# Softmax denominators of an attention step carried through DRAM, with the division of x moved to GpSimd

## What was changed

The reciprocals no longer pass through TensorE. VectorE adds 1e-9 to the sums itself and takes the reciprocal; SyncE writes the 128x4 tile transposed to one of four 4x128 DRAM buffers (`scale_out`, 512 elements of four bytes), waits for it, and reads each row back onto the 64 partitions of its head (`scale_in`, two DMAs). ScalarE copies the undivided x from PSUM to `xT` (`act_x`), and GpSimd multiplies it there in SBUF by the landed scale, in the fourth iteration after the cell's own (`pool_scale`). The loops of SyncE and GpSimd run four iterations longer, and the mixes and some weight preparations are scheduled one to three steps later.

```diff
+        rows = [nc.dram_tensor(f"rows{i}", (4, P), F32).ap() for i in range(4)]
...
-        den, recip, scale_x = ab("den", [P, 2, 4]), [ab(f"recip{i}", [P, 4, D]) for i in range(2)], ab("scale_x", [P, HB])
+        den, scale_x = ab("den", [P, 4, 4]), [ab(f"scale_x{i}", [P, HB]) for i in range(4)]
...
-        MIX_AT, LOW_OF = (5, 6, 10, 11, 15, 16, 20, 21), {8: 0, 9: 1, 13: 2, 14: 3, 18: 4, 19: 5}
-        WEIGHTS_AFTER, WEIGHTS_AT, LOW_AT = (6, 14, 18), (7, 17, 22), (12, 23)
+        MIX_AT, LOW_OF = (7, 8, 12, 13, 17, 18, 22, 23), {10: 0, 11: 1, 15: 2, 16: 3, 20: 4, 21: 5}
+        WEIGHTS_AFTER, WEIGHTS_AT, LOW_AT = (6, 14, 18), (9, 19, 25), (14, 24)
...
+        def scale_out(sp, c):
+            sp.wait_ge(recip_done, c + 1)
+            if c >= 4:
+                sp.wait_ge(d_scale[c % 4], 32 * (c // 4))
+            sp.dma_start(rows[c % 4].rearrange("n q -> q n"), den[:, c % 4, :], allow_slow_non_contiguous=True).then_inc(d_rows[c % 4], 16)
+
+        def scale_in(sp, c):
+            sp.wait_ge(d_rows[c % 4], 16 * (c // 4 + 1))
+            if c >= 4:
+                sp.wait_ge(xT_done, c - 3)
+            for u in range(2):
+                row = rows[c % 4].rearrange("(j u) q -> u j q", u=2)[u]
+                sp.dma_start(scale_x[c % 4][u * D:(u + 1) * D, :].rearrange("d (j q) -> d j q", j=2), row.partition_broadcast(D)).then_inc(d_scale[c % 4], 16)
...
-            for c in range(CELLS):
-                load_cell(sp, c)
+            for c in range(CELLS + 4):
+                if c < CELLS:
+                    load_cell(sp, c)
+                if 0 <= c - 3 < CELLS:
+                    scale_out(sp, c - 3)
+                if 0 <= c - 4 < CELLS:
+                    scale_in(sp, c - 4)
...
-        def pool_den(po, c):
-            po.wait_ge(probs_done, 4 * c + 4)
-            if c >= 2:
-                po.wait_ge(spread, c - 1)
-            po.tensor_scalar(den[:, c % 2, :], total[:, c % 2, :], 1e-9, None, ALU.add).then_inc(den_done, 1)
-
-        def pool_spread(po, c):
-            po.wait_ge(recip_done, c + 1)
-            if c >= 2:
-                po.wait_ge(spread_full, c - 1)
-            po.tensor_copy(recip[c % 2][:, :, :], den[:, c % 2, :].unsqueeze(2).broadcast_to([P, 4, D])).then_inc(spread, 1)
+        def pool_scale(po, c):
+            blk, b, hp = cell_at(c)
+            x = xT[:, hp, b, 1 + blk * HB:1 + (blk + 1) * HB]
+            po.wait_ge(x_out, c + 1)
+            po.wait_ge(d_scale[c % 4], 32 * (c // 4 + 1))
+            po.tensor_tensor(x, x, scale_x[c % 4][:, :], ALU.mult).then_inc(xT_done, 1)
...
             po.wait_ge(pool_const, POOL_ALL)
-            for c in range(CELLS):
-                pool_den(po, c)
-                if c >= 1:
-                    pool_spread(po, c - 1)
+            for c in range(CELLS + 4):
+                if c >= 4:
+                    pool_scale(po, c - 4)
                 if c == 0:
...
-            pool_spread(po, CELLS - 1)
-            po.wait_ge(spread, CELLS)
...
-        def pe_spread(pe, c):
-            pe.wait_ge(spread, c + 1)
-            if c >= 2:
-                pe.wait_ge(xT_done, c - 1)
-            for j in range(2):
-                ins = pe.transpose(spread_view(c)[:, j * P:(j + 1) * P], recip[c % 2][:, 2 * j:2 * j + 2, :].rearrange("p u d -> p (u d)"), ident[:, :])
-            ins.then_inc(spread_full, 1)
-
         def pe_weighted(pe, c):
             pe.wait_ge(d_v[c % 4], 16 * (c // 4 + 1))
             if c >= 2:
-                pe.wait_ge(xT_done, c - 1)
+                pe.wait_ge(x_out, c - 1)
...
-        def act_scale(ac, c):
-            ac.wait_ge(spread_full, c + 1)
-            if c:
-                ac.wait_ge(xT_done, c)
-            ac.activation(scale_x[:, :], spread_view(c), ACT.Copy).then_inc(scale_done, 1)
+        def act_x(ac, c):
+            blk, b, hp = cell_at(c)
+            for u in range(2):
+                ac.wait_ge(pv_done[u], c + 1)
+            ac.activation(xT[:, hp, b, 1 + blk * HB:1 + (blk + 1) * HB], x_view(c), ACT.Copy).then_inc(x_out, 1)
...
         def dve_recip(ve, c):
+            ve.wait_ge(probs_done, 4 * c + 4)
+            if c >= 4:
+                ve.wait_ge(d_rows[c % 4], 16 * (c // 4))
+            d = den[:, c % 4, :]
+            ve.tensor_scalar(d, total[:, c % 2, :], 1e-9, None, ALU.add).then_inc(den_done, 1)
             ve.wait_ge(den_done, c + 1)
-            d = den[:, c % 2, :]
             ve.reciprocal(d, d).then_inc(recip_done, 1)
...
-        def dve_x(ve, c):
-            blk, b, hp = cell_at(c)
-            for u in range(2):
-                ve.wait_ge(pv_done[u], c + 1)
-            ve.wait_ge(scale_done, c + 1)
-            ve.tensor_tensor(xT[:, hp, b, 1 + blk * HB:1 + (blk + 1) * HB], x_view(c), scale_x[:, :], ALU.mult).then_inc(xT_done, 1)
```

More of the change, by code:

```diff
@@ L123, in windowed_attention_mlp @@
         s_full, pv_done = ([sem(f"{n}{u}") for u in range(2)] for n in ("s_full", "pv_done"))
-        top, probs_done, pT_full, pT_act, pT_dve, den_done, recip_done, spread, spread_full, scale_done, xT_done = (
-            sem(n) for n in ("top", "probs_done", "pT_full", "pT_act", "pT_dve", "den_done", "recip_done", "spread", "spread_full", "scale_done", "xT_done"))
+        top, probs_done, pT_full, pT_act, pT_dve, den_done, recip_done, x_out, xT_done = (
+            sem(n) for n in ("top", "probs_done", "pT_full", "pT_act", "pT_dve", "den_done", "recip_done", "x_out", "xT_done"))
+        d_rows, d_scale = ([sem(f"{n}{slot}") for slot in range(4)] for n in ("d_rows", "d_scale"))
         chain = sem("chain")
@@ L165, in x_view @@
             return bank[:, O_BANK[c % 2], 0:HB]
-        def spread_view(c):
-            return bank[:, O_BANK[c % 2], HB:2 * HB]
         TABLES = [("first", 0), ("first", 1), ("odd", 1), ("first", 2), ("odd", 2), ("first", 3), ("odd", 3),
@@ L677, in tensor @@
                     pe_prob_transposes(pe, i - 1)
-                if 0 <= i - 2 < CELLS:
-                    pe_spread(pe, i - 2)
             branch(pe, chosen, general_tensor)
@@ L798, in scalar @@
                 if 0 <= i - 3 < CELLS:
-                    act_scale(ac, i - 3)
+                    act_x(ac, i - 3)
                 if i < CELLS:
@@ L997, in vector @@
                     dve_recip(ve, i - 1)
-                if 0 <= i - 3 < CELLS:
-                    dve_x(ve, i - 3)
                 if 0 <= i - 1 < CELLS:
```

## What the kernel has to compute

```python
scores = scale * np.matmul(q, k.transpose(0, 1, 3, 2)) + bias          # bias: slope times distance
scores = np.where(keep, scores, -1000000000.0)
a = np.exp(scores - np.max(scores, axis=-1, keepdims=True))
a = a / (np.sum(a, axis=-1, keepdims=True) + 1e-09)
x = np.matmul(a, v)                                                     # then (B, S, 512)
...
xk = mu_k * x + (1.0 - mu_k) * x_prev
xr = mu_r * x + (1.0 - mu_r) * x_prev
k = np.maximum(xk @ w_k, 0.0)
x = sigmoid(xr @ w_r) * (k * k @ w_v)
...
return x + np.maximum(layernorm(x) @ w_ch1, 0.0) @ w_ch2
```

## Baseline

| what | value |
|---|---|
| time, median of 3 runs | 539.01 us (538.98 to 539.11) |
| the profiled execution: its own time | 539.06 us |
| the profiled execution: span | 537.0 us |
| granted TensorE clock, all 40 slices | 9 (90% or more of full speed) |
| TensorE matmul busy | 528.2 us (98%) |
| ScalarE busy | 254.9 us (47%) |
| GpSimd busy | 235.1 us (44%) |
| VectorE busy | 219.8 us (41%) |
| chain that ended last | TensorE 95%, VectorE 1%, ScalarE 1% |
| last cell's multiply into `xT` starts at | 93.3 us |

### One profiled run, no edit

How to read it: one execution, slowest core, us unless ns; L and a number is a source line. 1 busy time by engine, 2 the same in 40 slices (tenths; PEclk the granted TensorE clock), 3 DMA queues, 4 the chain that set the end, 5 groups by cost and what they waited for, 6 DMA issues and landing times.

```text
span 537.0 us, 7679 instructions
## 1 busy us (share of the span) xinstructions
PE 528.2 (98%) x2776; PEld 427.2 (80%) x2776; DVE 219.8 (41%) x530; ACT 254.9 (47%) x509; POOL 235.1 (44%) x169
## 2 busy tenths in 40 slices
PE   6999999999999999999999999999999999999997
PEld 5878787888878888888888788888888888888885
DVE  6898884524883142200158841322334013221002
ACT  6789884655775344312147764454223114433110
POOL 3467665335334434435344335334443435335341
PEclk9999999999999999999999999999999999999999
DMA  5756651232322223232343232233342234232202
GB/s 176 195 155 193 197 168 42 79 118 78 100 91 85 79 85 112 79 114 81 88 147 119 82 115 79 79 101 96 81 115 78 79 117 156 80 113 84 83 36 78
DMA packets 51736, 56.85 MB, mean 106 GB/s; under 512 B 4081, under 2 KB 40945, under 8 KB 51697
## 3 DMA queue, kind: packets, MB, share of 16 engines
q1 hardware_dynamic: 49824, 53.20, 32.3%
q10 hardware_dynamic: 1872, 3.15, 1.6%
HBM read 53.19 MB, written 3.15 MB: 105 GB/s over the span
## 4 chain that ended last, share of the span: by engine, by line
PE 95%; DVE 1%; ACT 1%; issue 1%; DVEq 0%
PE bank L593 14%; PE bank L649 8%; PE bank L580 8%; PE bank L582 8%; PE bank L648 8%; PE bank L652 8%; PE bank L585 6%; PE bank L587 6%; PE bank L548 4%; PE bank L528 4%; PE bank L610 4%; PE bank L613 4%; PE bank L609 4%; PE bank L513 4%; PE bank L631 1%; PE bank L536 1%
## 5 line engine op out<-in xcount | busy, mean ns | idle before, releaser
L467 POOL TENSOR_TENSOR wlo<-raw,whi 128x1024 fp32r<-128x1024 f32 x78 | 188.4, 2416 | 253.8 <-PE bank L593 144.6
L723 ACT ACTIVATE whi<-raw 128x1024 fp32r<-128x1024 f32 x75 | 79.2, 1056 | 90.3 <-PE bank L652 90.3
L920 DVE SCALAR_TENSOR_TENSOR up_lo<-bank,up_hi 128x512 fp32r<-128x512 f32 x48 | 33.2, 692 | 109.3 <-ACT up_hi L769 109.3
L580 PE MATMUL bank<-z_hi,whi 128*128 128x512 f32 x192 | 75.9, 395 | 0.0
L649 PE MATMUL bank<-whi,up_lo 128*128 128x512 f32 x192 | 75.7, 394 | 0.0
L648 PE MATMUL bank<-whi,up_hi 128*128 128x512 f32 x192 | 75.6, 394 | 0.0
L582 PE MATMUL bank<-z_lo,whi 128*128 128x512 f32 x192 | 75.6, 394 | 0.0
L652 PE MATMUL bank<-wlo,up_hi 128*128 128x512 f32 x192 | 75.5, 393 | 0.0
L769 ACT ACTIVATE up_hi<-bank 128x512 fp32r<-128x512 f32 x48 | 28.7, 597 | 75.1 <-PE bank L593 75.1
L585 PE MATMUL bank<-up_lo,whi 128*128 128x512 f32 x144 | 57.2, 397 | 0.9 <-DVE x_f L929 0.9
L587 PE MATMUL bank<-up_lo,whi 128*128 128x512 f32 x144 | 56.7, 394 | 0.0
(11 more groups left out here) (104 smaller groups left out, 759.0 us busy)
## 6 DMA issues: line engine op xcount, KB each, us to landing
raw<-in_moe_w_ch SPq DMA_DIRECT2D x48, 512.0 KB, 3.5
qk_cell<-in_qk_cells SPq DMA_DIRECT2D x24, 308.0 KB, 3.9
raw<-in_moe_w_k SPq DMA_DIRECT2D x12, 512.0 KB, 3.5
raw<-in_moe_w_v SPq DMA_DIRECT2D x12, 512.0 KB, 3.8
v_cell<-in_v_cells SPq DMA_DIRECT2D x24, 192.0 KB, 2.4
raw<-in_moe_w_r SPq DMA_DIRECT2D x6, 512.0 KB, 3.5
out<-x_tok ACTq DMA_DIRECT2D x12, 256.0 KB, 2.4
counts_i<-in_n_local ACTq DMA_DIRECT2D x1, 1.0 KB, 2.4
```

Of the source, the lines that this page charges most:

```text
L467: po.tensor_tensor(wlo[u % 2][:, :], raw[u % NW][:, :], whi[u % NW].bitcast(F32), ALU.subtract).then_inc(w_lo, 1)
L580: pe.matmul(o, hi[:, a], z_hi[:, c, :], start=c == 0, stop=False, skip_group_check=True)
L723: ac.activation(whi[u % NW], raw[u % NW][:, :], ACT.Copy).then_inc(w_hi, 1)
```

## Measured

Slower: a run takes 23.7% more time than it did.

The kernel with the change takes 668.71 us (median; 663.55 to 677.65, 4 runs) against 539.06 us (4 runs). It is slower by 129.7 us. The slowest run, 677.65 us, counts as slow and is left out of the ratio, which is 1.237, 95% interval 1.2311 to 1.2429. That run is also the profiled one, 1.3% over the median, with a span of 675.8 us; what follows is read from it.

A forecast was written before the change was run, and what follows sets the result against it. The prediction took TensorE to bound attention and the MLP: 539.0 us, less 5.3 for the spreading transposes, plus 1.3 for ScalarE, with transfers fitting, gave 535.0 us, range 533.2 to 541.0.

The forecast's parts named there:

- Attention is bound by TensorE, and its gain of up to 5.3 us reaches the end: Attention: spreading transposes leave TensorE, cutting a head pair's step from 3.26 to 3.04 us; at most 5.3 us over 24 cells.
- the sum: Whole kernel: 539.0 us less 5.3 gained on TensorE plus 1.3 lost again, giving 535.0 us.
- ScalarE will cost 1 to 1.5 us of it, VectorE gains a tiny add: Attention: ScalarE falls behind in steps with a mix copy, taking 1 to 1.5 us; VectorE trades a multiply for an add.
- 512 four-byte writes cost about 0.3 us of the queue, as 512 four-byte reads do: SyncE queue in attention: each cell's reciprocal writes take 0.3 us, priced from small-element loads; 2.3 of 3.04 us used altogether.
- The broadcasts cost 0.4 us a cell and fit: SyncE queue in attention: 128 KB of broadcast reads per cell take 0.4 us, within 2.3 of a 3.04 us step.
- The strongest way to slower: four-byte writes at several times the price of reads, or SyncE's wait holding back the loads, 545 us: Attention: transfers set a 3.5 us step, 6 us more, 545 us; slower of any kind had chance 0.25.

## Afterwards

### Why the prediction was wrong

**The main cause.** The kernel became 129.7 us slower because each of the 24 cells writes its 512 reciprocals to DRAM in four-byte pieces packed side by side, sixteen to every 64 bytes, and this holds up the DMA engines. With the same 512 four-byte writes laid 64 bytes apart, waited for as in the change (the broadcasts reading an input), the kernel took 546.5 us in place of 668.7, and a write landed in 3.7 us in place of 16.4. Written in 16-byte pieces into the same 2 KB it took 550.1 us. With no write at all it took 541.4 us. What in the way to DRAM does this, and over how long a stretch, stays open.

**How it reached the end.** By runs with parts left out: no write 541.4 us; the write added, with no broadcast (the read back onto the partitions) waiting for it, 616.7 (+75.3); that wait added, and the broadcasts reading what was written, 668.7 (+52.0). The first step is occupancy: the cell loads behind the writes are held in the same engines. In the run without the wait the 2,464-byte packets of q and k took 378 ns in the mean, where they took 121 before, and between 20 and 100 us a load of q and k landed in 12.1 us in place of 3.5. The second is order: SyncE waits for a write issued one cell earlier before it issues the next loads, so the attention runs in turns of 18.84 us for two cells, 9.4 us a cell in place of 3.26. This wait is dear only because the write lands late: with the writes 64 bytes apart and the wait kept, the kernel took about 5 us more than with no write (546.5 against 541.4).

**Step by step.**

- *Attention is bound by TensorE, and its gain of up to 5.3 us reaches the end.* The binding was read rightly for the kernel before, but only a part of the gain is there to take: with all transfers left out the kernel took 538.0 us against 539.6 beside it, 1.6 us better, where the sum had 4.0 (5.3 less 1.3).
- *ScalarE will cost 1 to 1.5 us of it, VectorE gains a tiny add.* ScalarE was the right engine to fear, but the term was too small: with all transfers left out, 3.7 of the 5.3 us did not come. There, from 20 to 90 us, ScalarE's exponentials hold 11.9% of the chain of waits, 1.8% before. The add was not tiny either. Alone it takes 0.16 us; next to a long GpSimd instruction up to 1.94 us, ending with it, and in the kernel without transfers the 24 adds spent 8 us waiting, though only one of them, 1.74 us, lies on the chain. How the missing gain divides between ScalarE, the add and the later mixes is read from the trace alone; no run isolates it. In the change as measured the add costs little (24 adds, 4.5 us), as the slow transfers leave room. The Trainium skill, "SBUF — State Buffer", section "Who interferes with whom", states that a `tensor_scalar` of VectorE can enter a mode in which it contends with GpSimd for a shared pair of ports, and that whoever issues first keeps the pair for the whole instruction while the other is blocked. The trace agrees as far as it shows, which is not the mode: the add began during GpSimd's 2.36 us subtraction and ended 0.03 us after it, while the reciprocal behind it never left 177 to 178 ns.
- *512 four-byte writes cost about 0.3 us of the queue, as 512 four-byte reads do.* This is the step that failed. The price was taken from reads that went from DRAM to SBUF; that of a write hung on where its neighbours went, which the estimate did not ask. The packets were as short as assumed (nearly all 9 ns); the time fell on what came behind them. Against the run without the write it came to 127.3 / 24 = 5.3 us a cell, 3.1 of them (75.3 / 24) with no broadcast waiting. The same 512 writes 64 bytes apart, waited for, came to some 5 / 24 = 0.2 us a cell, so 0.3 was not too small for four-byte writes as such, only for packed ones. The Trainium skill, "DMA: Bandwidth & Descriptors", section "Why small descriptors are slow (HBM only)", gives small packets a fixed overhead each. The runs show that this is not the whole price: with the same number of equal packets the landing was 16.4 us packed and 3.7 us spread.
- *The broadcasts cost 0.4 us a cell and fit.* Nearly: the broadcasts took the kernel from 538.0 us with no transfers to 541.4 us with no write, +3.4, and in the latter TensorE waited 4.0 us for loads of q and k. The two runs were on different chips, whose kernels before differed by 0.5 us.
- *The strongest way to slower: four-byte writes at several times the price of reads, or SyncE's wait holding back the loads, 545 us.* Both came, the first feeding the second: the forecast's own way to be wrong was the right one, at a fraction of its size. It was priced as a step of 3.5 us; the step was 9.4. The error was to take a cost that had never been measured in this direction for a multiple of one that had, and to let it move the top of the range to 541 only.

### What to carry to other kernels

A transposing store of single elements to DRAM was not priced here by its bytes, its packets, or the time of like loads: packed sixteen to 64 bytes, the writes stalled the transfers behind them in the engines. So try such values 64 bytes apart, or written in larger pieces (16 bytes were enough here), and look at the packets that follow rather than at the small ones. A queue that issues in order and waits for a round trip turns a late landing into late loads for everyone behind it. And before a small VectorE operation is taken as free, look at what GpSimd runs at that moment.

### What the runs showed of the hardware that had not been expected

- Four-byte packets of mostly 9 ns each are followed by packets of other transfers that take up to 8.7 us; the cost of a packed write shows up on its successors.
- A spacing of 64 bytes was enough here: 546.5 us against 548.4 at 512 bytes, one run each.
- A VectorE `tensor_scalar` on four elements a partition took 1.94 us at most beside a GpSimd instruction, the `reciprocal` on the same tile 0.18 us always. Not every GpSimd instruction held it: at 30.0 us of the kernel without transfers an add took 0.16 us beside a GpSimd `tensor_scalar` that ran through all of it.
- TensorE's granted clock fell while it waited half of the time. A window of 20 us of after and two of 1 us (start:end, length, busy us and count of TensorE, weight loads, VectorE, ScalarE, GpSimd, then clock, DMA share, GB/s):

```profile
60.00:80.00 20.00, 11.37 (x69) 8.83 (x69) 6.23 (x27) 5.74 (x20) 4.58 (x4) 0.67 0.90 68
...
109.00:110.00 1.00, 0.00 (x0) 0.00 (x0) 0.00 (x0) 0.00 (x0) 0.00 (x0) 1.00 0.52 32
...
113.00:114.00 1.00, 0.90 (x4) 0.85 (x6) 0.00 (x0) 0.00 (x0) 0.03 (x1) 0.50 1.18 213
```

  The 0.67 is a mean of full and half clock (2.4 and 1.2 GHz): it was 1.00 around 109 us, when TensorE had just gone idle, and 0.50 at 113 us, when the next scores began and took 1.92 us where they took 0.98 before. As the chain of waits from 100 to 140 us held no TensorE work, this is not a cause of the loss there.
